# Turning a head's attention output back in three TensorE products instead of five

### What does this kernel compute?

```python
def _attn_ref(q, k, v, tau):
    scale = 1.0 / np.sqrt(q.shape[-1])
    scores = scale * np.matmul(q, k.transpose(0, 1, 3, 2))
    thresh = np.max(scores, axis=-1, keepdims=True) - tau
    scores = np.where(scores >= thresh, scores, -1000000000.0)
    scores = scores - np.max(scores, axis=-1, keepdims=True)
    attn = np.exp(scores)
    attn = attn / (np.sum(attn, axis=-1, keepdims=True) + 1e-09)
    return np.matmul(attn, v)            # (4, 8, 576, 64)

x = attn_out.transpose(0, 2, 1, 3).reshape(2304, 512)
x = _moe_ref(x, ...)    # expert = argmax of normalized x @ normalized expert_emb.T
out = _moe2_ref(x, ...)
```

### What does the change do?

The chunks of queries get other places in the turned tile `pT`, so that chunks 0 and 1 land in the same 128 columns of `oT`, one in its upper and one in its lower 64 partitions, and chunks 2 and 3 likewise. One product with both 72-column matrices side by side (144 columns) turns back two chunks; the fifth chunk keeps a product of 72 columns. The order of the four transposes in `turn_rest` changes with the places, and the copy of their result writes one contiguous range. `o_ps` holds the same 360 columns in the same order afterwards.

```diff
-    AT = (0, P, HQ, HQ + P, 2 * P)
+    AT = (HQ, REM, HQ + P, REM + P, 0)
+    WINDOW = (2 * P, 0)
+    RESTS = (1, 3, 0, 2)
...
-    pT = [ar2(f"pT{i}", [P, CH * S + REM], F32) for i in range(2)]
+    pT = [ar2(f"pT{i}", [P, CH * S], F32) for i in range(2)]
...
-                for c in range(FULL):
-                    ins = nc.tensor.transpose(o_ps[0:LASTK, c * P:(c + 1) * P], prob[n % 2][c][:, S - LASTK:S],
+                for at, c in enumerate(RESTS):
+                    ins = nc.tensor.transpose(o_ps[0:LASTK, at * P:(at + 1) * P], prob[n % 2][c][:, S - LASTK:S],
                                               ident[:, :])
...
                         ins = nc.tensor.matmul(o_ps[h * D:(h + 1) * D, 0:HQ], v1[n % 2][0:rows, kc, :],
-                                               turned_p(n)[0:rows, kc, 2 * P * h:2 * P * h + HQ],
+                                               turned_p(n)[0:rows, kc, WINDOW[h]:WINDOW[h] + HQ],
                                                start=kc == 0, stop=kc == FULL)
...
-                for c, (at, h) in enumerate(((0, 0), (P, 0), (REM, 1), (REM + P, 1), (0, 1))):
-                    ins = nc.tensor.matmul(o_ps[:, c * OW:(c + 1) * OW], oT[n % 2][:, at:at + P],
-                                           IE[:, n % H, h, :], start=True, stop=True)
+                both = IE[:, n % H, :, :].rearrange("d h w -> d (h w)")
+                for i in range(2):
+                    at = REM + i * P
+                    nc.tensor.matmul(o_ps[:, 2 * i * OW:2 * (i + 1) * OW], oT[n % 2][:, at:at + P],
+                                     both, start=True, stop=True)
+                ins = nc.tensor.matmul(o_ps[:, FULL * OW:CH * OW], oT[n % 2][:, 0:P],
+                                       IE[:, n % H, 1, :], start=True, stop=True)
                 ins.then_inc(s_tr, 1)
...
-                at = FULL * S
-                dst = pT[n % 2][0:LASTK, at:at + 2 * HQ].rearrange("p (h q) -> p h q", q=HQ)[:, :, 0:2 * P]
-                nc.scalar.activation(dst, o_ps[0:LASTK, :].rearrange("p (h q) -> p h q", h=2),
+                nc.scalar.activation(turned_p(n)[0:LASTK, FULL, REM:S], o_ps[0:LASTK, :],
                                      ACT.Copy).then_inc(s_re, 1)
```

### Where does the old version spend its time?

The page is one execution under the profiler, slowest core; times in us unless marked ns, Lnnn a source line. Parts: engine busy times, 40 slices in busy tenths (PEclk is TensorE's granted clock), DMA queues, the critical chain, the costliest instruction groups (busy, mean ns, idle before and its releaser), DMA issues. The chain is left out here.

```text
span 1174.4 us, 18334 instructions
## 1 busy us (share of the span) xinstructions
PE 1099.0 (94%) x5875; PEld 867.0 (74%) x5876; DVE 636.4 (54%) x1222; ACT 560.4 (48%) x997; POOL 522.3 (44%) x496
## 2 busy tenths in 40 slices
PE   4989999889999689999999999799999999999997
PEld 3766677666776468888888887578788788788896
DVE  5876988887887222212212221565655555565654
ACT  4775678677777122222222221654445444444444
POOL 7555566676563253754476445123123222213121
PEclk8998999999999789999999999899999999999999
DMA  3465223234221365778767785100010000000000
GB/s 106 139 206 190 70 80 99 56 106 135 70 70 34 130 248 209 233 278 301 250 238 280 256 297 189 45 9 28 1 45 19 9 36 27 9 36 19 1 37 19
DMA packets 59937, 135.34 MB, mean 115 GB/s; under 512 B 24280, under 2 KB 28120, under 8 KB 57056
## 3 DMA queue, kind: packets, MB, share of 16 engines
q0 software_dynamic: 14496, 84.94, 20.7%
q1 hardware_dynamic: 45376, 49.58, 14.1%
HBM read 76.83 MB, written 19.92 MB: 82 GB/s over the span
## 5 line engine op out<-in xcount | busy, mean ns | idle before, releaser
L1364 POOL TENSOR_TENSOR gl<-rc,gh 128x512 fp32r<-128x512 f32 (+1 forms) x80 | 92.9, 1183 | 300.4 <-ACT gh L1492 300.4
L984 POOL TENSOR_TENSOR ring<-raw,ring 128x1024 f32 (+1 forms) x64 | 151.1, 2393 | 46.2 <-DMA ring<-raw 46.1
L560 DVE TENSOR_REDUCE nmx<-sc_ps 128x1 f32<-128x576 f32 x160 | 120.4, 752 | 54.9 <-PE sc_ps L326 53.8
L446 ACT ACTIVATE ering<-sc_ps,nmx 128x576 f32<-128x576 f32 x160 | 118.0, 738 | 31.0 <-DVE nmx L560 30.5
L325 PE MATMUL sc_ps<-khl,qhh 128*128 128x288 f32 x320 | 109.7, 357 | 21.8 <-POOL khl L771 12.2
L1542 DVE TENSOR_SCALAR rc<-c_h 128x512 f32<-128x512 f32 (+1 forms) x80 | 51.0, 638 | 137.3 <-ACT ea L1479 135.8
L1395 PE MATMUL c_h<-c_xT,ring 128*128 128x512 f32 (+2 forms) x320 | 120.7, 377 | 3.1 <-DVE c_xT L1516 3.1
L457 ACT ACTIVATE pT<-t_ps 128x512 f32<-128x512 f32 (+1 forms) x160 | 90.2, 564 | 67.8 <-PE t_ps L343 56.3
L1396 PE MATMUL c_h<-c_xT,ring 128*128 128x512 f32 (+2 forms) x320 | 120.9, 378 | 0.0
L1397 PE MATMUL c_h<-c_xT,ring 128*128 128x512 f32 (+2 forms) x320 | 119.6, 374 | 0.0
L375 PE MATMUL o_ps<-pT,v 128*64 128x320 f32 (+1 forms) x640 | 109.6, 457 | 9.4 <-DMA v<-in_v_dram 8.6
(11 more groups left out here) (199 smaller groups left out, 2378.5 us busy)
## 6 DMA issues: line engine op xcount, KB each, us to landing
ring<-raw POOLq DMA_DIRECT2D x16, 2048.0 KB, 10.8
raw<-in_moe_w_dram POOLq DMA_DIRECT2D x14, 2048.0 KB, 9.7
q_in<-in_q_dram SPq DMA_DIRECT2D x64, 144.0 KB, 2.8
k_in<-in_k_dram SPq DMA_DIRECT2D x64, 144.0 KB
xs<-rows_in SPq DMA_DIRECT2D x25, 256.0 KB, 3.9
slots_out<-ys SPq DMA_DIRECT2D x25, 256.0 KB, 4.5
v<-in_v_dram SPq DMA_DIRECT2D x32, 128.0 KB
first<-in_moe_w_dram SPq DMA_DIRECT2D x2, 2048.0 KB, 11.2
```

The costliest lines, as they stand in the source:

```text
L446: nc.scalar.activation(flat(ering[g % 2]), halves(sc_ps[g % NS]), ACT.Exp, bias=nmx[:, g % 4:g % 4 + 1]).then_inc(s_e, 1)
L560: nc.vector.reduce_max(nmx[:, at:at + 1], halves(sc_ps[g % NS]), AX_XY, negate=True).then_inc(s_max, 1)
L984: ins = nc.gpsimd.tensor_tensor(ring[:, bass.ds(side, 1), 2 * u + 1, w].rearrange("p o w -> p (o w)"), raw[u][:, w], ring[:, bass.ds(side, ...
```

### How fast was the old version?

| | before |
|---|---|
| median of 3 runs | 1174.52 us (1173.22 to 1178.9) |
| profiled execution, span | 1174.4 us |
| TensorE (PE) busy | 1099.0 us, 94% |
| PE weight load (PEld) busy | 867.0 us, 74% |
| VectorE (DVE) busy | 636.4 us, 54% |
| ScalarE (ACT) busy | 560.4 us, 48% |
| GpSimd (POOL) busy | 522.3 us, 44% |
| `out_T` (L389), attention, first and last start | 37.5 and 386.2 us |

### Faster or slower?

Change in run time: -0.33%.

The kernel after takes 1172.98 us (median of 20 runs), the kernel before 1176.78 us (20 runs). The ratio is 0.9967, with a 95% interval of 0.9955 to 0.998: 0.33% faster, about 3.9 us. The forecast was a gain of about 4 us.

The account below looks back on a forecast made before the run. The prediction took TensorE to set the pace of an undisturbed head. Of 7 to 14 us leaving TensorE, 3 to 6 us would reach the end; about 4 us off 1174.5 gave 1170.5 us, range 1165.0 to 1174.5.

Parts of the forecast that it names:

- What the three products save on TensorE: Output turn on TensorE: falls from 1.10 us to 0.66 to 0.87 us, freeing 7 to 14 us over 32 heads.
- What becomes of it: Rest transposes wait for ScalarE's os copy, coming forward only 0.1 to 0.2 us a head, 3 to 6 us in all.
- VectorE's mask: In some heads the mask holds the scores, 11.0 us over 15 waits; there the gain is smaller.
- The way to the other side: Attention stage: denser stream costs TensorE granted clock, some 11 us against 4 us gained, near 1181 us; 0.05 for slower.

### Why was the prediction right?

**What the three products save on TensorE: in size right.** The prediction bounded the new output turn between 0.66 and 0.87 us, from the pitch of 0.11 us of a 72-column record and 0.16 us of a 320-column one. (The latter was the busy time of eight records, with the end of the last one; from start to start they take 1.23 us, 0.15 us each, which changes little.) In the trace of the kernel after the turn takes 0.70 us, where it took 1.10 us, so 0.40 us a head leave TensorE, 12.8 us over 32 heads. Twice the columns cost almost nothing: six records in 0.70 us are 0.12 us each, ten in 1.10 us were 0.11 us each. The page "TensorE: Matmul & The Clock Gate" of the Trainium skill (section "Back-to-back issue gap") states that in a stream of weight loads and matmuls the spacing is set by both. The trace fits this as far as it goes: each record has its own 128x128 weight load, and with that unchanged, 144 columns instead of 72 hardly raised the pitch. No run here changed the weight load.

**What becomes of it: right, and the main cause of the outcome.** The prediction said that most of the saving would end in a wait of the rest transposes (the last turned pieces of the next head, which go into the same PSUM bank) for ScalarE's copy of the output to `os`, since that copy is held by the exponential ahead of it in ScalarE's program and not by the output turn. For the kernel after the trace shows it: in an undisturbed head the copy starts 1.32 us after the output turn starts, against 1.33 us with five products. From the start of the output turn to the rest transposes it was 2.02 us and is 1.85 us, 0.17 us less, inside the forecast 0.1 to 0.2 us. Their weight loads waited for os 7 times and 3.3 us in total before, and 28 times and 11.1 us after. So 12.8 us left TensorE's work, 7.8 us came back as this wait and 1.5 us as a wait for the mask (below); 3.5 us should remain. In the two traces the stretch from the first to the last os copy became 3.3 us shorter, and the kernel gained 3.9 us (2.4 to 5.3 us by its interval). That these figures lie so close is in part luck: single executions of the kernel before lie between 1172.6 and 1183.1 us. The two stretches themselves, from the start of an output turn to the rest transposes, fell from 73.1 to 69.0 us, summed over 31 heads.

Two heads of the kernel after show the rule by its exception. In them the output turn starts later against ScalarE's work (the exponential starts 0.35 us after the turn does, and not 0.69 us), the exponential is out of the way when the turn's result is there, the copy starts 0.99 us after the turn does, and the rest transposes start 1.66 and 1.65 us after it, without a wait: there nearly the whole 0.40 us is kept.

**One half of that reason was wrong for the kernel before.** There the output turn held the copy as well, until the same moment as ScalarE's order. With five products and the copy moved ahead of the exponential, nothing of ScalarE's stood before the copy, it waited 0.53 us for the output turn, and it started 1.33 us after the turn's start, as before. The forecast does not suffer by it, since taking away one of two limits that end together frees nothing; but a reader of the clean head alone could not know which of the two held the copy.

Three runs on the chip hold this up. With three products and the os copy moved ahead of the exponential, the wait fell from 11.1 to 0.3 us and the kernel from 0.9967 to 0.991 of the time before (0.988 to 0.994). With one 144-column product made twice in each head, 7.7 us of added TensorE work cost about 1.3 us (0.9978 against 0.9967 of the time before). With the new places but five products, the time was 0.9991 of that before (0.9971 to 1.001), no difference that can be told from none, and the rest transposes of its undisturbed heads started 2.01 us after the output turn, as before.

The page "Perfetto Trace Analysis" of the Trainium skill (section "Tensor Engine Instruction (MATMUL, LD_WEIGHTS)") states that ScalarE and VectorE take their instructions in strict order. ScalarE's rows in the kernel after agree: TensorE went on from the output turn at 180.27, the exponential started at that moment too, and the os copy started at 180.89 behind it; with the copy ahead of the exponential in the program, it started 0.24 us after TensorE went on (186.93 against 186.69).

**VectorE's mask: right that it takes part of the gain, by another wait than the one named.** The prediction lowered the gain for heads in which the mask holds the scores, and gave 15 waits for the masks of the chunks of 128. Those stayed at 11.9 us with both kernels. It was the mask of the short fifth chunk that took something: in four heads it holds the scores right behind the output turn, and TensorE's wait for it rose from 4.4 to 5.9 us, 1.5 us or nearly 0.40 us a head. So these four heads saved next to nothing. No run took the mask away.

**The way to the other side did not occur.** The denser stream was to cost granted clock. The profiled executions had a mean granted clock of 0.973 before and 0.976 after, and 0.97 with both from 30 to 380 us, in the attention. No run shows the 11 us that this was to cost.

**What the prediction did not see.** It took the os copy's delay for a fixed one, from an undisturbed head. In four of the 32 heads of the kernel before, the exponential waited for VectorE's row maxima, and the copy and then the rest transposes waited with it, up to 0.92 us. Moving the copy ahead of the exponential with the old five products gained 0.38% by itself (0.9943 to 0.9981 of the time before), where nothing to speak of had been expected. The two longest of these waits, 0.92 us each, are the same before and after, so they did not touch the forecast; but in one head of the kernel after, at 269.7 us, a late exponential cost 1.7 us of the 11.1 that was not there before.

**What stays open.** With the copy ahead of the exponential, three products gain about 3 us (by the medians) to 6 us (by the ratios) over five, and not the 12.8 us that leave TensorE. The rest transposes do come sooner, by 10.2 us summed over 31 heads, but from the first to the last os copy only 2.6 us of it are left. In the profile of that kernel TensorE waits 15.4 us for the mask and 12.6 us for v's transfers, against 10.9 and 9.4 us with five products. These two point to where most of the rest went; no run took them away.

### What carries over to other kernels?

Before counting an engine's saved work as time, find the next instruction on that engine with a wait, and ask what releases it: here a copy that stood behind an unrelated exponential in another engine's program, so that 0.40 us saved were worth 0.17 us. A small gain with a new short wait in every round is a sign that the order on the releasing engine can be changed, and one move of two lines was worth a further 0.57% of the time before, by the best value, against 0.33% for the change itself; the intervals (some 0.2 to 0.9% and 0.2 to 0.45%) don't tell which is larger. Where two limits end at the same moment, a trace names one of them, and only a run that moves one shows the other. Read the disturbed rounds as well as the clean one: the clean head said that the move was worth nothing to the old kernel, and it was worth 0.38%, the larger part of it in the others.

### What did the hardware show that was not expected?

Doubling the moving columns of a float32 product from 72 to 144 hardly changed the pitch of its records at the 128x128 weight load in front of each: 0.11 us a record with 72 columns alone, 0.12 us on average with four of 144 and two of 72. The pair of records of one more 144-column product cost 0.24 us.
